# Attention drain written out, part of w123 loaded in it, and g kept in six PSUM banks

**Profile.** One profiled execution on the slowest core, in us unless ns is written; L12 is line 12 of the kernel. 1 busy time (PEld: TensorE's weight loads), 2 busy tenths in 40 slices (PEclk: granted clock), 3 DMA queues, 4 the chain that ended last, 5 costly groups with the idle time before them and its releaser, 6 DMA issues.

```text
span 383.2 us, 10438 instructions
## 1 busy us (share of the span) xinstructions
PE 357.1 (93%) x4324; PEld 199.2 (52%) x4324; DVE 224.4 (59%) x406; ACT 169.9 (44%) x266; POOL 71.2 (19%) x80
## 2 busy tenths in 40 slices
PE   7588999999998789959987899999999999999997
PEld 3577787888786344423323344444444444444444
DVE  2687999999998526635776445444444444444400
ACT  1345455554645202035464544555544444455521
POOL 2000000000000100000004434433333333333310
PEclk9999999999999999987998999999999999999999
DMA  7996799999999939999500100211111111111122
GB/s 287 379 380 229 266 388 411 417 412 418 409 375 418 375 116 392 421 420 404 230 0 3 55 29 31 81 56 55 54 53 50 49 49 50 53 55 55 55 82 82
DMA packets 20793, 78.00 MB, mean 204 GB/s; under 512 B 2720, under 2 KB 2976, under 8 KB 16672
## 3 DMA queue, kind: packets, MB, share of 16 engines
q1 hardware_dynamic: 20768, 77.67, 51.8%
HBM read 68.22 MB, written 9.44 MB: 203 GB/s over the span
## 4 chain that ended last, share of the span: by engine, by line
PE 61%; DVE 20%; DMA 8%; issue 6%; ACT 3%; POOL 1%; SPq 0%; DVEq 0%; ACTq 0%; POOLq 0%
PE bank L648 34%; DMA ring<-experts 5%; DVE arena L739 3%; DVE rowmax L733 3%; DVE rowsum L712 3%; DMA arena<-kT 3%; PE pair_t L631 3%; PE pair_x L631 3%; PE pair_s L631 3%; PE pair_x L418 3%; PE pair_s L393 2%; DVE w_max L917 2%; PE pair_x L582 2%; PE pair_x L554 2%; PE pair_x L427 2%
## 5 line engine op out<-in xcount | busy, mean ns | idle before, releaser
L648 PE MATMUL bank<-ring 128*128 128x512 f16 x630 | 145.7, 381 | 3.3 <-POOL ring L1173 3.1
L648 PEld LDWEIGHTS bank<-ring 128*128 128x128 f16 x630 | 61.3, 98 | 79.9 <-issue 6.7
L1173 POOL TENSOR_TENSOR ring<-ring 128x512 f16<-128x512 f32 x54 | 62.6, 1162 | 108.9 <-ACT ring L1086 108.9
L1086 ACT CAST ring<-ring 128x512 f16<-128x512 f32 x54 | 33.2, 617 | 55.2 <-DVE ring L953 55.2
L945 DVE SCALAR_TENSOR_TENSOR ring<-pair_x,ring 128x512 f32<-128x512 f32 x27 | 18.7, 691 | 42.2 <-ACT ring L1080 42.0
L945 DVE SCALAR_TENSOR_TENSOR ring<-pair_s,ring 128x512 f32<-128x512 f32 x27 | 18.7, 691 | 41.1 <-ACT ring L1080 41.1
L393 PE MATMUL pair_s<-arena 64*64 64x64 f32 x1152 | 28.3, 224 | 5.9 <-DVE arena L739 2.8
L418 PE MATMUL pair_x<-arena 64*64 64x64 f32 x1152 | 28.8, 224 | 3.0 <-issue 2.0
L393 PEld LDWEIGHTS pair_s<-arena 64*64 64x64 f32 x1152 | 25.9, 134 | 7.8 <-issue 7.3
L418 PEld LDWEIGHTS pair_x<-arena 64*64 64x64 f32 x1152 | 26.6, 134 | 4.2 <-issue 4.2
L1093 ACT ACTIVATE ring<-bank,unscale 128x512 f32<-128x512 f32 x35 | 23.8, 683 | 10.3 <-PE bank L648 10.3
(11 more groups left out here) (136 smaller groups left out, 436.7 us busy)
## 6 DMA issues: line engine op xcount, KB each, us to landing
ring<-experts SPq DMA_DIRECT2D x29, 1024.0 KB, 9.6
arena<-qT SPq DMA_DIRECT2D x18, 512.0 KB, 5.5
arena<-kT SPq DMA_DIRECT2D x18, 512.0 KB, 6.5
arena<-v SPq DMA_DIRECT2D x18, 512.0 KB, 7.0
out<-ring SPq DMA_DIRECT2D x35, 256.0 KB, 2.0
arena<-w SPq DMA_DIRECT2D x12, 384.0 KB, 17.7
arena<-experts SPq DMA_DIRECT2D x3, 1024.0 KB, 12.8
work<-wout SPq DMA_DIRECT2D x1, 1024.0 KB, 8.8
```

The lines of the kernel that those rows point to most:

```text
L648: mm = pe.matmul(bank[6 + m % 2][:, :], left, right, start=(r == 0), stop=(r == 3 * FB - 1))
L1086: act.copy(h_hi[par][:, f, :], h32[f % 2]).then_inc(hi_done, 1)
L1173: pool.tensor_tensor(h_lo[par][:, f, :], h32[f % 2], h_hi[par][:, f, :], ALU.subtract)\
```

**Old kernel.**

| what | before |
|---|---|
| median of 3 runs | 381.56 us (381.14 to 383.2) |
| profiled execution, own time | 385.02 us |
| profiled execution, span | 383.2 us |
| PE, DVE, ACT, POOL busy | 357.1, 224.4, 169.9, 71.2 us |
| mean granted TensorE clock | 0.982 of full speed |
| DMA | 78.00 MB, mean 204 GB/s |

**Task.**

```python
# q, k, v: 8 batches x 8 heads x 576 tokens x 64;  chunk = 64
attn = softmax(q_c @ k_c.T / 8);  x = (attn @ v_c)            # -> 4608 tokens x 512
logits = x @ phi                                              # 4608 x 32 slots
d = softmax over tokens;  slot_input = d.T @ x                # 32 x 512
for e in range(8):                                            # 4 slots per expert
    slot_out[e] = relu(slot_input[e] @ w1[e]) @ w2[e]         # 512 -> 1024 -> 512
c = softmax over slots;   y = c @ slot_out                    # 4608 x 512
h = max(y @ w1, y @ w2, y @ w3)                               # 768 wide ("w123")
out = h @ w_out                                               # 4608 x 512
```

**Modification.** It does five things. The last steps of attention are written out on TensorE, VectorE and ScalarE, in a new order, with PSUM and SBUF places of their own for the last quantum, and without some keep_warm calls. Four of the twelve pieces of w123 are loaded right after the last attention buffers come free, into the places of prob and probT, and wout is loaded whole before the later experts instead of in two parts. The maxima of those four pieces, and the steps on wout, are taken between experts. The six g products stay in six PSUM banks, and are split to fp16 pairs from there instead of from a copy. The first half of expert 7's hidden product goes ahead of expert 6's second product, the second half behind it. In the first group of the last stage project goes ahead of hidden.

```diff
+        EARLY_W = 4
+        def w_piece(n):
+            return w_sb[:, (n // 2 + FB - EARLY_W // 2) % FB, n % 2 * 2:n % 2 * 2 + 2]
...
+        logitT_last = here(2 * P)
+        xT_last = arena[:, 8 * QW:9 * QW].rearrange("p (t b n) -> p t b n", t=2, b=DB)
+        ps_lT_last = bank[2][:, 0:2 * P]
+        ps_l_last = bank[2][:, 2 * P:2 * P + 2 * SLOTS].rearrange("p (t s) -> p t s", t=2)
-        ps_acc_half = [bank[7], bank[3]]
+        ps_acc_half = [bank[1], bank[3]]
+        ps_g = [bank[n] for n in (3, 0, 1, 2, 4, 5)]
+        def h_bank(g, f, i):
+            return bank[(3, 6, 7)[i]] if isinstance(g, int) and g == f == 0 else bank[3 - 3 * (f % 2) + i]
...
# SP: the queue
+            sp.wait_ge(summed, QUANTA)
+            for n in range(EARLY_W):
+                if n == 2:
+                    sp.wait_ge(lT_done, QUANTA)
+                load_w(n)
             sp.wait_ge(slots_done, GROUPS - 1)
-            sp.dma_start(wout_a, wout_rows[:, 0:GT, :]).then_inc(wout_a_in, 16)
+            sp.dma_start(wout_sb, wout.rearrange("(b p) n -> p b n", p=P)).then_inc(wout_in, 16)
             for n in range(EARLY, 4 * EXPERTS):
...
-                if n == EARLY + 8:
-                    sp.wait_ge(h1_done, 4)
-                    sp.dma_start(wout_b, wout_rows[:, GT:FB, :]).then_inc(wout_b_in, 16)
             sp.wait_ge(mm2_done, 5)
-            for n in range(2 * FB):
...
+            for n in range(EARLY_W, 2 * FB):
+                load_w(n)
...
# TensorE: the drain
-            for g in range(GROUPS, GROUPS + 2):
-                body(g, g % 2)
+            n = QUANTA - 1
+            values(n - 1, 0, GROUPS - 1, 0, (shifted, QUANTA))
+            turn_probs(n, 1)
+            part_logits(n - 2)
+            values(n, 1, GROUPS - 1, 4, (xT_in_sb, n))
+            turn_x(n - 1, 0, pair_s)
+            sum_logits(n - 2)
+            turn_x(n, 1)
+            part_logits(n - 1)
+            part_logits(n, xT_last, ps_lT_last)
+            sum_logits(n - 1)
+            sum_logits(n, logitT_last, ps_l_last)
+            dispatch(GROUPS - 2, 1)
             pe.wait_ge(lT_in_sb, QUANTA)
             pe.wait_ge(h1T_zero, 1)
-            pe.wait_ge(acc_done, GROUPS)
             for j in range(4):
-                pe.matmul(ps_acc2[32 * j:32 * j + 32, :], h1T[0][:, 0, :], acc[:, :], start=True, stop=False,
+                pe.matmul(ps_acc2[32 * j:32 * j + 32, :], h1T[0][:, 0, :], x_tile(0), start=True, stop=False,
                           tile_position=(0, 32 * j), skip_group_check=True)
-            keep_warm(4, bank[0])
...
# TensorE: the last expert, and g
-                            keep_warm(2 + b, bank[7])
+                            keep_warm(2, bank[7])
...
+            e = EXPERTS - 2
+            expert_turn(e)
+            expert_hidden(e + 1, range(0, 2))
+            expert_out(e)
+            turn_combine(4)
+            expert_hidden(e + 1, range(2, 4))
+            expert_turn(e + 1)
+            expert_out(e + 1)
...
             def g_sum(f):
                 pe.wait_ge(part_in_sb, f + 1)
-                wait(pe, g_raw_done, f - 1)
-                pe.matmul(bank[f % 2][:, 0:384], sel[:, :, :].rearrange("p r s -> p (r s)"), g_part[f % 2],
+                if f == 0:
+                    pe.wait_ge(cT_in_sb, 5)
+                pe.matmul(ps_g[f][:, 0:384], sel[:, :, :].rearrange("p r s -> p (r s)"), g_part[f % 2],
...
-                    if f % 2:
-                        pe.wait_ge(g_raw_done, FB)
-                    pe.wait_ge(g_ready, f + 1)
-                    pe.wait_ge(cT_in_sb, 5)
+                    pe.wait_ge(g_ready, (1, 4, FB, FB, FB, FB)[f])
...
-            for f in range(1, FB - 1):
+            for f in range(1, FB):
                 g_blocks(f)
                 g_sum(f - 1)
-            g_sum(FB - 2)
-            keep_warm(1, bank[5])
-            g_blocks(FB - 1)
-            keep_warm(2, bank[5])
             g_sum(FB - 1)
-            keep_warm(6, bank[5])
             hidden(0, 0)
             hidden(0, 1)
-            keep_warm(4, bank[6])
+            pe.wait_ge(h_done, 1)
+            keep_warm(3, bank[7])
             for f in range(FB):
-                hidden((f + 2) // FB, (f + 2) % FB)
                 for m in range(2):
                     project(0, 0, 3 * FB * m + 3 * f, 3)
+                hidden((f + 2) // FB, (f + 2) % FB)
...
# VectorE: the drain, then between the experts
-            groups(dve, body)
+            for i in range(QUANTA - 1):
+                step(i // 2, i // 2 % 2, i % 2)
+            n, g = QUANTA - 1, GROUPS - 1
+            greatest_scores(n, 1)
+            shift(n, 1)
+            normalise(n - 2, 1, 3, g - 1)
+            sums(n - 1, 0)
+            invert(n - 1, 0)
+            sums(n, 1)
+            invert(n, 1)
+            keep_logits(n - 3)
+            group_sum(g - 2)
+            normalise(n - 1, 0, 0, g, pair_s)
+            normalise(n, 1, 1, g)
...
-            between = {0: [],
+            between = {0: [lambda: greatest_w123(0), lambda: greatest_w123(1)],
                        1: [combine_shift],
-                       2: [lambda: greatest_wout(0)],
-                       3: [combine_normalise],
-                       4: [combine_split],
-                       5: [lambda: greatest_wout(1), scale_wout],
-                       6: [lambda: split_wout(0), lambda: split_wout(3)],
+                       2: [lambda: greatest_w123(2), lambda: greatest_w123(3), lambda: greatest_wout(0)],
+                       3: [combine_normalise, lambda: greatest_wout(1)],
+                       4: [combine_split, scale_wout],
+                       5: [lambda: split_wout(0), lambda: split_wout(3)],
+                       6: [],
                        7: []}
...
# ScalarE: g split from PSUM
-            def copy_sum(f):
...
-                act.activation(g_split[:, 384 * f:384 * f + 384], g_raw[:, f, :], ACT.Copy,
+                act.activation(g_split[:, 384 * f:384 * f + 384], ps_g[f][:, 0:384], ACT.Copy,
                                scale=g_scale[:, 0:1]).then_inc(g_hi, 1)
...
             g_high(0)
-            copy_sum(FB - 1)
-            for f in range(1, AHEAD):
-                g_high(f)
+            g_high(1)
+            copy_part(FB - 1)
+            g_high(2)
+            g_high(3)
             first(0, 0)
+            g_high(4)
+            g_high(5)
+            high(0, 0, 0)
             first(0, 1)
-            high(0, 0, 0)
```

More of the change, by code:

```diff
@@ L37 @@
 WARM = 12
-AHEAD = 3
 SCALE = DH ** -0.5
@@ L97, in soft_moe_kernel @@
         assert later[0] <= RING * UNIT
-        work = sb("work", [P, 6032])
+        X_END = 6032
+        work = sb("work", [P, X_END + (FB - GT) * D])
         place = [0]
@@ L107, in soft_moe_kernel @@
         logitT = here(2 * P)
-        place[0] = work.shape[1] - 4 * 2 * D
+        logitT_last = here(2 * P)
+        xT_last = arena[:, 8 * QW:9 * QW].rearrange("p (t b n) -> p t b n", t=2, b=DB)
+        place[0] = X_END - 4 * 2 * D
         x_sb = [here(2 * D) for _ in range(4)]
@@ L120, in soft_moe_kernel @@
         h1 = here(256)
[L122 to L126, removed]
+        wout_sb = work[:, X_END - GT * D:].rearrange("p (f n) -> p f n", f=FB)
+        assert place[0] <= X_END - GT * D
         warm = sb("warm", [P, 512], F16)
@@ L200, in soft_moe_kernel @@
         w_in = [sem(f"w_in{n}") for n in range(2 * FB)]
-        wout_a_in = sem("wout_a_in")
-        wout_b_in = sem("wout_b_in")
+        wout_in = sem("wout_in")
         s_done = sem("s_done")
@@ L290, in wait @@
                 eng.wait_ge(s, n)
-        def groups(eng, body):
-            for g in range(GROUPS + 2):
-                body(g, g % 2)
         def has_group(g):
@@ L340, in _, with load_w @@
                 sp.dma_start(unit[n], experts[n]).then_inc(unit_in[n], 16)
-            wout_rows = wout.rearrange("(b p) n -> p b n", p=P)
+            def load_w(n):
+                f, blocks = n // 2, slice(n % 2 * 2, n % 2 * 2 + 2)
+                sp.dma_start(w_piece(n), w123[f].rearrange("p (b n) -> p b n", b=DB)[:, blocks])\
+                    .then_inc(w_in[n], 16)
+            sp.wait_ge(summed, QUANTA)
[3 more added lines that the diff above has]
+                load_w(n)
             sp.wait_ge(slots_done, GROUPS - 1)
-            sp.dma_start(wout_a, wout_rows[:, 0:GT, :]).then_inc(wout_a_in, 16)
+            sp.dma_start(wout_sb, wout.rearrange("(b p) n -> p b n", p=P)).then_inc(wout_in, 16)
             for n in range(EARLY, 4 * EXPERTS):
@@ L405, in turn_probs, with values @@
                 mm.then_inc(pT_done, 1)
-            def values(i, u, g):
+            def values(i, u, g, first=4, free=None):
                 settled()
@@ L411, in values @@
                 pe.wait_ge(pT_sb, i + 1)
-                pe.wait_ge(xT_in_sb, i + 1)
+                pe.wait_ge(*(free or (xT_in_sb, i + 1)))
                 for c in range(4):
@@ L417, in values @@
                             h = 64 * (c % 2)
```

(216 more changed lines are left out.)

20 lines of the change are left out of this document (5 added, 15 removed).

**Estimate beforehand.** The prediction took the kernel, where the change acts, as bound by the order in which weights arrive. About 10 us gained at the first projection passes through the last stage: 381.6 - 10.5 gives 371 us, range 367 to 376.

**Outcome.** Change in run time: +3.4%.

The kernel after takes 396.28 us (median of 4 runs, 392.17 to 400.31) against 381.90 us before (4 runs). The ratio is 1.034 with a 95% interval of 1.025 to 1.043, so it is slower by 13 to 14 us. A ratio and its interval leave out, as slow, an execution more than 1.5% above the fastest of its kernel (here the one of 400.31 us). The profiled execution is that one (span 398.5 us). Its stretches show what happens; the totals are compared by medians.

What follows compares the result with a forecast made beforehand.

Steps and rivals of the forecast that it cites:

- is full of TensorE work and passes the gain on: Stage after the first projection: full of TensorE work, so the gain reaches the total, 381.6 - 10.5 giving 371 us.
- the first projection: Start of the last stage: projected at 193 us instead of 203.24, a gain of 10 us.
- the way to a slower time: Start of last stage: new order of hidden and project eats the 10 us gain, 384 us; chance of slower 0.05.
- half clock through want of warm-up matmuls: Start of last stage, slower case: new order with fewer warm-up matmuls leaves TensorE at half clock; 384 us, slower 0.05.
- late expert weights: Expert weight loading, slower case: early w123 pieces delay the experts' own weights; 384 us, chance of slower 0.05.
- the gap from 130 to 140 us: Nearly empty transfer queue, 133.7 to 140 us: added bytes close it, last transfer near 181.5 us instead of 187.6.
- the drain: Drain that expert 0 waits for, before its weight buffers come free: shortened by an estimated 4 to 5 us.
- the last maximum: VectorE's w123 maxima: four move between experts, the other eight follow arrivals and end near 183 us, 11 us earlier.
- g_scale: Step after the w123 maxima: would stand near 184.5 us instead of 195.8, with g products within 3 us behind.
- the early pieces: Four w123 pieces (1.57 MB) put into the transfer gap with 0.5 MB of wout; together they take 5.2 us.
- the six banks: The g products: 0.48 us copies go away, but hidden(0, 1) falls behind four splits; counted as nothing.

**Why the prediction was wrong.**

**The main cause.** The kernel after is slower because, in the first group of the last stage, project was put ahead of hidden on TensorE while ScalarE still copies the next hidden product (first) ahead of casting the current one (high). The next projection needs the low half made from that cast; the cast stands behind the copy, the copy waits for the next hidden product, and that now stands behind the projection before. Each engine then waits for the other in a ring, and each of the first steps takes 5.7 to 6.5 us, where it takes 2.0 to 2.6 with the old order put back. With that one order undone and all else of the change kept, the kernel took 374.8 us instead of 396.3; with that one order put into the kernel before, it took 405.6 instead of 383.75. The two differences, 21.5 and 21.8 us, agree. With the new order kept and the two calls on ScalarE exchanged, the kernel took 379.1 us.

**The step that failed.** The prediction said that the last stage "is full of TensorE work and passes the gain on", and its sum has no term for the new order. It treated the stage by its busy share, instead of following one step of its first group through the queues. From the first projection to the first run of twelve matmuls the kernel before took 14.5 us and the kernel after 36.3: the gain of 8.5 us at the first projection was lost there and 13.3 us more. Behind that run the step does hold: from there to the end of the trace it is 165.4 us in the kernel before and 165.4 us with the old order put back. The prediction named the new order of hidden and project as the way to a slower time, but gave slower 5 chances in 100, and a wrong mechanism: half clock through want of warm-up matmuls, late expert weights, and a time of 384 us. The half clock is there, but the warm-up matmuls do not decide it: the kernel before, with all of them, fell to 0.50 as soon as it had the new order. Nor is it the main part: with five warm-up matmuls in each turn of the ring the clock stood at 1.00 from 200 us on, and the kernel still took 389.7 us. And the wait for expert 7's weights ended at 165.4 us with the old order put back, 5.2 us earlier than before, not later.

**It could be seen in the kernel.** The order on ScalarE, which the change left as it was from f = 1 on, was there to read: first(f + 1), then high(f). In the trace after, the cast stood for 4.6 us with its input ready, behind an instruction that waited for TensorE. The Trainium skill states on the page "PSUM — Partial Sum Buffer", in the section "Engine vs sequencer instructions", that the queues of ScalarE, VectorE and GpSimd are strict first in, first out, and that matmuls start in program order; the trace agrees, with the cast that waits 4.6 us and with each hidden product behind its projection. By that rule the ring follows from the two orders and the waits in the code.

**The part that held.** The rest of the forecast held nearly to its numbers, and is measured by the kernel with the old order put back. The transfers fill the gap from 130 to 140 us (392 and 408 GB/s there, where the queue had been nearly empty) and end about 180 us, where 181.5 was said; the drain ends 3.9 us earlier (slot_inT starts at 134.09 instead of 137.97 us), where 4 to 5 was said; the last maximum ends at 182.0 us, where 183 was said; g_scale stands at 183.7 us, where 184.5 was said; the first projection starts at 191.57 us, where 193 was said. That kernel is faster than before by 8.9 us by medians (2.5%, interval 1.8 to 3.2%), where 10.5 was forecast (the forecast's own step, 203.24 less 193, gives 10.2). The points read off above come from one execution of each kernel, and these two differ by 12.7 us, so they show a little more than the medians do. No run takes the parts of this gain (the drain, the early pieces, the six banks) one by one. So the change holds a gain of about 9 us and a loss of about 21.5, and the forecast had only the first.

**What to carry to other kernels.**

When two engines feed each other, write down both queues for one step and look for a ring: an instruction of A waits for one of B, which stands behind another of B that waits for A's next. Moving one line on one engine can close such a ring without a new dependency, and the other engine's order decides whether it does. Here both orders changed gave 379.1 us, neither 374.8, and that of TensorE alone 396.3. The mark of it here was a stretch in which no engine was busy more than half of the time, with the clock at its lower level: look for an instruction whose input was ready long before it started.

**What the runs showed of the hardware.**

The granted clock added to the cost of the ring. In the kernel after it fell from 1.00 to 0.50 (2.4 to 1.2 GHz) as the last stage began: ahead of the first projection, at 194.72 us, TensorE ran only the three warm-up matmuls, between two waits of 1.20 and 1.16 us, and that projection of six matmuls already took 2.72 us instead of 1.46. With the old order put back, a hidden product stood in the second of these waits, and the first projection took 1.46 us. In the kernel after the clock then stood between 0.50 and 0.79 in each 5 us from 195 to 235 us, and was at 0.98 in 235 to 240 us, after the first run of twelve matmuls. So a wait that leaves TensorE idle was paid for a second time, here with about 6.5 of 21.5 us. The four executions of the kernel after took 392.17, 395.43, 397.13 and 400.31 us at mean clocks of 0.969, 0.956, 0.957 and 0.940: the shortest had the highest clock and the longest the lowest.
